# The second routing: router columns in four column groups of TensorE, x tiles in the weight staging buffer, one group of tiles, last sums written plainly

## The edit

The router's weights for each of the four slices of 128 features (9 columns) are put into a column group of their own (columns 0, 32, 64 and 96 of TensorE's array), each with a matmul that is not accumulated over the others. Their results, 32 partitions apart, are emptied by VectorE as one 128x128 tile, turned whole, and summed over the four by a reduction on VectorE. The x tiles are loaded straight from the rows x_moe1 into six places of the staging buffer, two tiles in each, with no copy x_part; the last set of weight pieces before the second mixture loads after the tiles have been turned. Tiles 0 and 1 are turned within the first mixture's end. The second routing runs as one group of twelve tiles. The last expert's sums are written into x_more without addition.

```diff
-        GROUPS = (((0, NT),), ((0, NT // 2), (NT // 2, NT)))
+        GROUPS = (((0, NT),), ((0, NT),))
-        x1_sb = rows_in[:, :, 0:D]
+        X1_PIECES = NT * D // (PC * D)
+        x1_sb = stage[:, 0:X1_PIECES, :].rearrange("p j (t d) -> p (j t) d", d=D)
 # SyncE
-            for g in range(PIECES, ready):
-                if g == ready - PIECES // 2:
-                    land(0)
-                    ...
-                    for rows in base_rows:
-                        eng.dma_start(part_dram[rows, :], x1_dram[rows, 0:D]).then_inc(s_part, 16)
+            last_set = ready - PIECES
+            for g in range(PIECES, last_set):
                 load_piece(g)
                 land(AIR - 1)
-            eng.wait_ge(s_part, 16 * BASES)
+            land(0)
+            ...
+            eng.wait_ge(round_sems["yfree"], eng.snap(total, min_val=0, max_val=E * ROUNDS) + 1)
+            for i in range(X1_PIECES):
+                eng.wait_ge(s_lo, last_set + i - 2 * PIECES + 1)
+                eng.dma_start(x1_sb[:, i * per:(i + 1) * per, :], by_tile[:, i * per:(i + 1) * per, 0:D])\
+                   .then_inc(s_x1[i], 16)
+            for i in range(X1_PIECES):
+                eng.wait_ge(s_x1[i], 16)
             eng.sem_inc(s_may_put, ROUNDS)
             ...
-            for t in range(NT):
-                if t == NT - 1:
-                    ...
-                if t >= XR:
-                    eng.wait_ge(s_x1t, t - XR + 1)
-                eng.dma_start(x1_sb[:, t % XR, :], part_dram.rearrange("(p t) d -> p t d", t=NT)[:, t, :])\
-                   .then_inc(s_x1[t % XR], 16)
+            for part in range(PARTS):
+                eng.wait_ge(s_put_sums[part], all_rounds * 16)
+            eng.dma_start(more_logit[:], more_dram.rearrange("(p t) e -> p t e", t=NT)).then_inc(s_more, 16)
+            for g in range(last_set, ready):
+                if g - last_set < X1_PIECES:
+                    eng.wait_ge(s_x1t, (g - last_set + 1) * per)
+                load_piece(g)
+                land(AIR - 1)
 # TensorE
             def second_logits(t):
-                if t >= 2:
+                if t < 2:
+                    eng.wait_ge(s_quarter_nought, t + 1)
+                else:
                     eng.wait_ge(s_gte, t - 1)
                 for i in range(DK):
-                    last = eng.matmul(gt_place(t)[0:E + 1], wgate2[:, i, :], xt_b[t % 2][:, i, :],
-                                      start=(i == 0), stop=(i == DK - 1))
+                    at = i * GROUP_COLS
+                    last = eng.matmul(quarter_place(t)[at:at + LOGITS], wgate2[:, i, :], xt_b[t % 2][:, i, :],
+                                      start=True, stop=True)
             def turn_logits(t):
                 eng.wait_ge(s_gte, t + 1)
-                eng.transpose(second_place(t, t + 1), gt_sb[:, t % 2, :],
-                              ident[0:E + 1, 0:E + 1]).then_inc(s_gl, 1)
+                eng.transpose(turned_place(t), gt_sb[:, t % 2, :], ident).then_inc(s_gl, 1)
 # TensorE, end of the first mixture
-                keep_busy(8, ps_unit[0])
+                for t in range(2):
+                    turn_tile(t)
                 turn_y(eng.snap(number, min_val=0, max_val=E * ROUNDS), 0, logits=True)
 # TensorE, second routing
-            keep_busy(8, ps_unit[0])
-            eng.wait_ge(s_xt_idle, 1)
             for t in range(NT + 2):
+                if 2 <= t < NT:
+                    turn_tile(t)
                 if 1 <= t <= NT:
                     eng.wait_ge(s_x1te, t)
                     second_logits(t - 1)
                 if t >= 2:
                     turn_logits(t - 2)
+            eng.wait_ge(s_xt_idle, 2)
+            keep_busy(16, ps_turn)
+            for group in GROUPS[1]:
+                ranks(1, group)
+                lists(1, group)
 # GpSimd, put(): the sums
-                                               oob_is_err=False, compute_op=ALU.add)\
-                           .then_inc(s_put_sums[t], 16)
+                                               oob_is_err=False).then_inc(s_put_sums[t], 16)
 # VectorE
+            for t in range(NT):
+                eng.wait_ge(s_quarter, t + 1)
+                if t >= 2:
+                    eng.wait_ge(s_gl, t - 1)
+                eng.tensor_copy(gt_sb[:, t % 2, :], quarter_place(t)).then_inc(s_gte, 1)
 # VectorE, route(1, ...)
-                    eng.wait_ge(s_gl, t1)
+                    for a, b in ((t0, 2 * DK), (2 * DK, t1)):
+                        eng.wait_ge(s_gl, b)
+                        ps = both if a < 2 * DK else bank[6]
+                        then(eng.tensor_reduce(
+                            logit2[:, a:b],
+                            ps[:, 0:(b - a) * P].rearrange("p (t i c) -> p t c i", i=DK, c=GROUP_COLS)
+                            [:, :, 0:LOGITS, :], AX.X, ALU.add))
                     eng.wait_ge(s_more, 16)
-                    then(eng.tensor_tensor(
-                        logit2[:, tiles], second_place(t0, t1).rearrange("p (t e) -> p t e", t=T),
-                        more_logit[:, tiles], ALU.add))
+                    then(eng.tensor_tensor(logit2[:, tiles], logit2[:, tiles], more_logit[:, tiles], ALU.add))
```

More of the change, by code:

```diff
@@ L162, in build @@
     more_dram = nc.dram_tensor("x_more", (N, LOGITS), F32, kind="Internal").ap()
-    part_dram = nc.dram_tensor("x_part", (N, D), F32, kind="Internal").ap()
     keep = ExitStack()
@@ L194, in build @@
         ps_first = [ps_x] + ps_out[1:]
-        ps_rank, ps_list, ps_x1 = bank[1], bank[0], (bank[6], bank[0])
+        ps_rank, ps_list, ps_x1 = bank[1], bank[0], bank[0:2]
         ps_more = ps_out[0][:, W:W + PARTS * LOGITS]
@@ L306, in build @@
         col_f = sb_in(routing, "col_f", [P, 2, NT])
-        gt_sb = sb_in(routing, "gt_sb", [E + 1, 2, P])
-        XR = PARTS
         second = ExitStack()
         xt_b = [sb_in(second, f"xt_b{i}", [P, DK, P]) for i in range(2)]
+        gt_sb = sb_in(second, "gt_sb", [P, 2, P])
         second.close()
@@ L359, in build @@
         s_xst = [sem(f"s_xst{i}") for i in range(2)]
-        s_gt = [sem(f"s_gt{m}") for m in range(2)]
+        s_gt = sem("s_gt")
         s_z = sem("s_z")
@@ L376, in build @@
         s_route = sem("s_route")
+        s_quarter = sem("s_quarter")
+        s_quarter_nought = sem("s_quarter_nought")
         s_gte = sem("s_gte")
@@ L385, in build @@
         s_lo = sem("s_lo")
-        s_x1 = [sem(f"s_x1{i}") for i in range(XR)]
+        s_x1 = [sem(f"s_x1{i}") for i in range(X1_PIECES)]
         BASES = 4
@@ L390, in build @@
         s_xt_idle = sem("s_xt_idle")
-        s_part = sem("s_part")
         s_may_put = sem("s_may_put")
@@ L484, in empty_job @@
                 if job[1] >= 2:
-                    eng.wait_ge(s_gt[0], job[1] - 1)
+                    eng.wait_ge(s_gt, job[1] - 1)
                 dst, src = xt_a[job[1] % 2][:], ps[:].rearrange("p (i n) -> p i n", i=DK)
@@ L497, in piece, with quarter_place, turned_place @@
             return buf[:].rearrange("p (j c) f -> p j (c f)", c=PC)[:, j, :]
-        GROUPS = (((0, NT),), ((0, NT // 2), (NT // 2, NT)))
+        GROUPS = (((0, NT),), ((0, NT),))
         group_no = {mg: i for i, mg in enumerate((m, g) for m in range(2) for g in GROUPS[m])}
-        by_act = [2 * t + 1 for t in range(NT)] + [2 * NT + t for t in range(GROUPS[1][1][0], NT, 2)]
+        by_act = [2 * t + 1 for t in range(NT)] + [2 * NT + t for t in range(1, NT, 2)]
         block = keep.enter_context(nc.Block())
-        def gt_place(t):
+        GROUP_COLS = P // DK
+        def quarter_place(t):
             return bank[3 - t % 2][:, 0:P]
-        def second_place(t0, t1):
-            ps = bank[5] if t0 < GROUPS[1][0][1] else bank[4]
-            return ps[:, t0 * (E + 1):t1 * (E + 1)]
+        def turned_place(t):
+            ps, at = (both, t) if t < 2 * DK else (bank[6], t - 2 * DK)
+            return ps[:, at * P:(at + 1) * P]
         @block.sync
@@ L617, in _ @@
+            for g in range(PIECES, last_set):
                 load_piece(g)
                 land(AIR - 1)
-            eng.wait_ge(s_part, 16 * BASES)
+            land(0)
+            eng.wait_ge(s_counted, 1)
+            eng.reg_load(counts, todo_i[0:1, 0:E])
+            eng.reg_mov(total, 0)
+            for e in range(E - 1):
+                eng.reg_add(total, total, counts[e])
+            eng.wait_ge(round_sems["yfree"], eng.snap(total, min_val=0, max_val=E * ROUNDS) + 1)
+            by_tile = x1_dram.rearrange("(p t) d -> p t d", t=NT)
@@ L620, in _ @@
+            per = NT // X1_PIECES
+            for i in range(X1_PIECES):
[4 more added lines that the diff above has]
+                eng.wait_ge(s_x1[i], 16)
             eng.sem_inc(s_may_put, ROUNDS)
             eng.reg_add(total, total, counts[E - 1])
-            eng.wait_ge(round_sems["xtp"],
-                        eng.snap(total, min_val=0, max_val=E * ROUNDS) * PARTS + (PARTS + 1))
@@ L625, in _ @@
-            for t in range(NT):
```

(55 more changed lines are left out.)

## The computation

```python
def _moe2_ref(x, w_skip, w_gate, w1, w2):       # x: (1536, 512), the first mixture's output
    do_compute = x @ w_skip > 0
    out = x.copy()
    xc = x[do_compute]
    logits = xc @ w_gate                         # 8 experts
    e_idx = np.argmax(logits, axis=1)
    probs = softmax(logits)
    gate_w = probs[np.arange(len(xc)), e_idx]
    for e in range(8):
        mask = e_idx == e
        h = np.maximum(xc[mask] @ w1[e], 0.0)
        y[mask] = gate_w[mask, None] * (h @ w2[e])
    out[do_compute] = xc + y
    return out
```

## Where the time went without the edit

| | before |
|---|---|
| median of 3 runs | 667.83 us (665.47 to 668.64) |
| profiled execution's own time | 665.87 us |
| its span | 663.4 us |
| TensorE busy | 620.8 us (94%) |
| VectorE busy | 367.9 us (55%) |
| ScalarE busy | 293.9 us (44%) |
| GpSimd busy | 237.9 us (36%) |
| granted TensorE clock, 431 to 439 us | 1.00 |
| granted TensorE clock, 439 to 466 us | 0.94 |
| granted TensorE clock, 466 to 478 us | 0.57 |

### One profiled run, no edit

The page is one execution under the profiler, slowest core; times in us unless marked ns, Lnnn a source line. Parts: engine busy times, 40 slices in busy tenths (PEclk is TensorE's granted clock), DMA queues, the critical chain, the costliest instruction groups (busy, mean ns, idle before and its releaser), DMA issues.

```text
span 663.4 us, 13555 instructions
## 1 busy us (share of the span) xinstructions
PE 620.8 (94%) x4054; PEld 551.5 (83%) x4054; DVE 367.9 (55%) x714; ACT 293.9 (44%) x536; POOL 237.9 (36%) x223
## 2 busy tenths in 40 slices
PE   6888848999999999999999999998699999999994
PEld 6567735999999999999999999985478888888883
DVE  5759985644535554364644536423564687656641
ACT  2657732433424443253433434433255475646621
POOL 2558303105527063370725527033112223231230
PEclk9999967999999999999999999998699999999998
DMA  9999881442926448283672926885296679568220
GB/s 305 326 285 305 301 295 53 155 152 55 269 66 180 140 93 264 54 213 94 150 207 54 273 65 157 236 251 113 72 330 208 208 220 357 160 187 266 40 50 13
DMA packets 57633, 119.79 MB, mean 181 GB/s; under 512 B 13588, under 2 KB 13972, under 8 KB 57568
## 3 DMA queue, kind: packets, MB, share of 16 engines
q1 hardware_dynamic: 39424, 94.59, 43.4%
q0 software_dynamic: 14304, 23.93, 17.2%
q10 hardware_dynamic: 3840, 0.49, 0.5%
HBM read 103.51 MB, written 23.50 MB: 191 GB/s over the span
## 4 chain that ended last, share of the span: by engine, by line
PE 84%; DMA 5%; DVE 4%; issue 2%; SPq 2%; POOLq 0%; ACT 0%; POOL 0%; DVEq 0%; ACTq 0%
PE bank L964 22%; PE bank L856 22%; PE bank L850 22%; PE bank L839 2%; DMA q_ring<-in_q 2%; PE bank L819 2%; PE bank L745 2%; PE bank L980 2%; PE bank L724 1%; DMA xg<-x_moe,ix_take 1%; PE bank L768 1%; PE bank L758 1%; PE bank L713 1%; PE bank L936 1%; DVE col_val L1778 1%
## 5 line engine op out<-in xcount | busy, mean ns | idle before, releaser
L1615 DVE TENSOR_TENSOR w_lo<-stage,w_hi x120 | 141.7, 1222 | 22.9 <-ACT w_hi L1097 22.1
L1097 ACT CAST w_hi<-stage x120 | 119.7, 1050 | 9.0 <-PE bank L964 8.9
L856 PE MATMUL bank<-unit_hi,w_hi 128*128 128x416 f32 x256 | 92.6, 362 | 0.0
L1873 DVE SCALAR_TENSOR_TENSOR unit_lo<-bank,unit_hi 128x416 fp32r<-128x416 f32 x64 | 37.9, 592 | 96.8 <-ACT unit_hi L1211 96.8
L850 PE MATMUL bank<-tok_hi,w_hi 128*128 128x416 f32 x256 | 90.5, 354 | 0.6 <-DVE tok_lo L1825 0.6
L1211 ACT ACTIVATE unit_hi<-bank 128x416 fp32r<-128x416 f32 x64 | 33.2, 519 | 129.9 <-PE bank L850 129.9
L856 PE MATMUL bank<-unit_lo,w_hi 128*128 128x416 f32 x256 | 90.2, 352 | 0.0
L850 PE MATMUL bank<-tok_hi,w_lo 128*128 128x416 f32 x256 | 89.7, 350 | 0.0
L856 PE MATMUL bank<-unit_hi,w_lo 128*128 128x416 f32 x256 | 89.7, 350 | 0.0
L1429 POOL DMA_INDIRECT x_more<-more_out,ix_put x32 | 51.6, 1614 | 42.2 <-DVE more_out L1844 26.3
L1441 POOL DMA_INDIRECT x_moe<-rows_out,ix_put x32 | 55.2, 1726 | 9.8 <-issue 9.8
(11 more groups left out here) (162 smaller groups left out, 1072.5 us busy)
## 6 DMA issues: line engine op xcount, KB each, us to landing
stage<-in_moe_w SPq DMA_DIRECT2D x128, 512.0 KB, 5.6
v_win<-in_v SPq DMA_DIRECT2D x24, 198.0 KB, 8.9
v_raw<-in_v SPq DMA_DIRECT2D x6, 528.0 KB, 13.4
x_moe<-rows_out SPq DMA_DIRECT2D x12, 260.0 KB, 3.6
kt<-in_k SPq DMA_DIRECT2D x8, 384.0 KB, 9.0
q_ring<-in_q SPq DMA_DIRECT2D x6, 512.0 KB, 9.6
x_att<-x_sb POOLq DMA_DIRECT2D x12, 256.0 KB, 5.8
x_part<-x_moe SPq DMA_DIRECT2D x4, 768.0 KB, 8.8
```

The source lines that it names most:

```text
L856: last = eng.matmul(ps_out[chunk][:, 0:W], w[:, WC // 2 + f, chunk * P:(chunk + 1) * P], h[:, f % UNITS, :], start=(f == 0 and i == 0), st ...
L1097: eng.copy(piece(w_hi[n % SETS], j), stage[:, j, :]).then_inc(s_hi, 1)
L1615: eng.tensor_tensor(piece(w_lo[n % SETS], j), stage[:, j, :], piece(w_hi[n % SETS], j).bitcast(F32), ALU.subtract)\
L1873: eng.scalar_tensor_tensor(unit_lo[:, f % UNITS, :], ps_unit[f % 2][:, 0:W], 0.0, unit_hi[:, f % UNITS, :].bitcast(F32), ALU.max, ALU.subt ...
```

## A guess before measuring

A chain through the second routing to the first gather was taken to set the end: more_logit back at 455.8 us plus 11.6 us gives 467.4 us, 5.9 us earlier; less 0.4 us, 5.5 us gained. Forecast 662.3 us, range 659.8 to 666.0 us.

## Measured

Faster: a run takes 0.87% less time than it did.

| | before | after |
|---|---|---|
| median of 20 runs | 666.87 us (663.47 to 669.90) | 660.26 us (657.64 to 664.30) |
| profiled execution's own time | 665.87 us | 660.48 us |
| its span | 663.4 us | 658.3 us |
| ratio after to before | | 0.9913, 95% interval 0.9896 to 0.9931 |

A forecast was written before the change was run, and what follows sets the result against it.

The forecast's parts named there:

- the first gather of the second mixture: Between the two mixtures: everything behind waits for this gather; issued at 467.4 us in place of 473.28 us, 5.9 us earlier.
- The pass over the tiles: TensorE between the mixtures: about 1.1 us a tile from about 439 us, through the twelve tiles near 452 us.
- four matmuls in place of eight passes: Router's product on TensorE: its four slices take four matmuls in place of eight passes of 1.04 us.
- the last wait: Before the second routing: TensorE finishes earlier, so more_logit is waited for last, issued at 450 us, back at 455.8 us.
- The routing behind the addition: From more_logit's return to the first gather: 8.6 us plus 3.0 us for one group of twelve tiles, 11.6 us.
- The way to the other side: Between the mixtures: eight weight pieces after the tiles delay last scatters and stored gates some 12 us; kernel 670 us.
- The 0.4 us taken off for a colder TensorE: Deduction from the gain for TensorE running colder: 0.4 us, leaving 5.5 us gained.

## Review

### Why the prediction was right

The main cause of the measured gain is that TensorE's pass over the twelve tiles no longer holds back the second routing. With the router's four products accumulated in one place again, and everything else of the change kept, the ratio to the kernel before was 1.0003 (0.9980 to 1.0026) in place of 0.9913. In the traces, counted from the start of the last expert's sums on VectorE, the last logits were added at 25.8 us in the kernel before, at 22.2 us there with one group of twelve tiles, at 20.5 us with the whole change but accumulated products, and at 13.2 us with the whole change. In the old kernel, plain sums alone gave 1.0010 and one group alone 1.0011: neither does anything measurable without the quick pass. Within the changed kernel the plain sums seem to count: with addition put back the gather was issued 1.9 us later and the ratio was 0.9950 (0.9930 to 0.9970). Not tried by themselves in the old kernel are the column groups and the x tiles in the staging buffer, so that the quick pass brings the gain alone isn't shown, only that there is none without it.

Point by point:

- The forecast said that the first gather of the second mixture, issued at 473.28 us before, sets when everything behind it starts, and would be issued at 467.4 us. It was issued at 467.50 us, and the kernel became 5.8 us faster by the ratio, with 5.5 us forecast. The time forecast was 662.3 us, the median 660.26 us; the kernel before measured 666.87 us over 20 runs where its first three gave 667.83 us, so 1.0 us of the difference of 2.0 us lies in the baseline, 0.3 us in the gain, and the rest between the medians (6.6 us apart) and the ratio.
- The pass over the tiles was forecast at 1.1 us a tile, through near 452 us. It took 1.03 us a tile, and the last turned logits ended at 451.9 us. The reason given, four matmuls in place of eight passes, was not what changed: the trace has eight rows for a tile in both kernels, of 289 and 275 ns each, and now they overlap far more. The Trainium skill, TensorEngine Tiling (Array Packing), Theoretical Speedup, gives up to 4 times for a dimension of 32 or less. The trace agrees as an upper bound: 1.04 us became 0.41 us, 2.5 times. The same page, Key Properties, says that a change of tiling mode drains TensorE; no added wait can be seen here, where the product starts about 0.6 us after the first transpose of a tile in both kernels (442.26 to 442.85 us before, 440.06 to 440.64 us after, on a granted clock of 1.00).
- The step that failed is that more_logit, the load of the last expert's sums, becomes the last wait, with its start at 450 us and its return at 455.8 us. I took the old issue of 1.33 us and the old landing of 5.81 us for the new one, and put nothing down for the write being plain: the four issues took 0.88 to 1.03 us in place of 1.33 to 1.57 us, the writes landed in 2.2 us in place of 3.9 us, and more_logit was asked for at 446.91 us and took 3.0 us. It was back before TensorE was through, and the logits were added at 452.53 us. With addition put back in the changed kernel it was asked for 10.7 us after the last sums in place of 7.6 us. That the load's old start was set by the scatter was wrong too: with plain sums in the old kernel the load was asked for 11.6 us after the last sums, against 11.5 us, because SyncE had it behind the load of the eleventh tile.
- The routing behind the addition was forecast at 11.6 us and took 15.0 us (452.53 to 467.50 us). The term itself was well sized, for with the products accumulated, and in the old kernel with one group, it took 11.3 us. What was missing is the other path to the gather: the last scatter of rows landed at 459.36 us, the gates' store waits for it and took 6.50 us, to 466.50 us. The two misses, 3.3 us early and 3.4 us late, cancelled. The right time for the gather is therefore partly luck.
- The way to the other side, weight pieces that delay the scatters and the gates by 12 us, did happen, in part. With the weights held back until the gates were stored, the last scatter landed in 4.0 us in place of 7.7 us and the gates in 2.9 us in place of 6.5 us, so the gates were stored some 7 us earlier counted from the last sums. The gather was issued only 3.7 us earlier, for then the index list set it, and the ratio stayed at 0.9922: the gather then took 6.3 us in place of 3.5 us beside the weights. With the weights loaded in the stretch where the queues were idle, both were short, the second slot began 2.1 us earlier, and the ratio was 0.9879 (0.9817 to 0.9941). The Trainium skill, DMA: Bandwidth & Descriptors, Issuing engines are not separate DMA queues, says that transfers started by different engines run on the same 16 DMA engines and interleave; the trace agrees, as the gates went out by ScalarE's queue and the weights by SyncE's, with a DMA share of 0.96.
- The 0.4 us taken off for a colder TensorE was about right in size and wrong in its cause. From the first gather's issue to the products of the second slot of 128 tokens the kernel took 16.5 us before and 17.1 us after. TensorE did run colder: 3.6 us of the first slot had a granted clock of 0.53. But in both kernels it then still waited for the second gather, by 0.99 and 0.23 us, which took 9.2 us to land before and 10.0 us after. So the lower clock was hidden behind that gather, and the gather's 0.8 us more is what shows; why it took longer isn't shown. With the weights loaded in the stretch where the queues were idle, the first slot's products ran at a granted clock of 1.00 (472 to 476 us), and from gather to second slot it still took 17.4 us, with a second gather of 9.7 us.

### What to carry to other kernels

When a wait is taken off a chain, follow every path that ends at the same instruction and not only the next one that was visible: here the index list, the load of the sums and the stored gates all led to one gather, and which came last changed between the variants. An engine's program order is such a path too: ScalarE's store of the gates, which waited for a scatter, held back the index columns behind it. Parts of a change that do nothing alone can count together: the plain sums moved the gather by 1.9 us once the tiles were quick. And transfers that are not urgent belong where the queues are idle: in the changed kernel the DMA share was 0.18 in the 13 us before the stretch where it was 0.96.

### What the runs showed of the hardware

An indirect scatter of 36-byte rows took GpSimd 1.33 to 1.57 us to issue with addition and 0.88 to 1.03 us without, in the last round; over all 32 the mean was 1.61 us and 1.04 us. It landed in 3.9 us and 2.2 us in the median, but part of that is other traffic. In the changed kernel, with the queues nearly idle in either case (a DMA share of 0.13 and 0.18), it landed in 3.2 us with addition and in 2.2 us without; in the old kernel, beside the tile loads (0.68 and 0.65), in 3.9 us and 3.6 us.

The clock after a short idle time was another surprise. The stretch of the changed kernel behind its first products of the second mixture (its granted clock is the figure after the last bracket):

```profile
472.70:476.30 3.60, 3.60 (x10) 2.83 (x9) 2.88 (x4) 1.58 (x2) 2.00 (x2) 0.53 0.98 352
```

and the like stretch of the changed kernel with the weights loaded earlier, where the queues were idle:

```profile
472.00:476.00 4.00, 4.00 (x19) 3.17 (x18) 3.13 (x5) 2.43 (x3) 1.99 (x2) 1.00 1.06 366
```

In the first TensorE had been idle for 1.5 us between the fillers (to 469.5 us) and the gathered rows, and ten matmul rows took 3.6 us; in the second the rows were there when the fillers ended, and nineteen took 4.0 us. The Trainium skill, TensorE: Matmul & The Clock Gate, Part 1: The HAM clock gate, says that the gate passes either half or all of the pulses; the mean of 0.53 agrees with nearly all of the stretch at the lower level. Four traces have such a stop at a granted clock of 1.00, with products behind it. After 1.51 us (changed kernel), 1.78 us (kernel before) and 2.55 us (changed kernel with the weights held back until the gates were stored) a stretch at the lower level followed, after 1.19 us (kernel before with plain sums) none did. Whether the length of the stop decides it, or what ran before, four stops don't show.
